# Routing, first gather and weight loads rescheduled in a fused retention and mixture-of-experts kernel

### What is the reference?

```python
for t in range(S):
    state = gamma[None, :, None, None] * state + np.einsum('bhd,bhe->bhde', k[:, :, t], v[:, :, t])
    y[:, :, t] = scale * np.einsum('bhd,bhde->bhe', q[:, :, t], state)
...
    for s in range(S):
        fresh_e = int(np.argmax(logits[b, s]))
        if s == 0 or local_gate[b, s] < 0.5:
            e = fresh_e
        else:
            e = prev_e if prev_e >= 0 else fresh_e
        prev_e = e
        ls = logits[b, s] - logits[b, s].max()
        p = np.exp(ls)
        p /= p.sum() + 1e-09
        h = np.maximum(x[b, s] @ w1[e], 0.0)
        out[b, s] = p[e] * (h @ w2[e])
```

### What was edited?

- The routing steps of a group in the attention loop stand later: `codes` at the start of the second step behind the group's last chunk and no longer at the end of the first, `cols` at that step's end, `rank` in the third step; VectorE's routing steps move with them and stand in other places among its work.
- The routing of the last two groups stands inside expert 0's first product. The steps that sort the experts and list overflow stand later.
- GpSimd scatters groups 0 and 1 in the loop, one step later than part of them was, and issues the first gather right behind its last decayed q; group 2's scatters follow the gather. GpSimd also splits two pieces of expert 0's second matrix.
- The four pieces of expert 0's first matrix are loaded ahead of chunks 4 to 7, and split at steps 4, 7, 9 and 10. A product waits for each split piece by itself.
- The identity is loaded once and copied by ScalarE, and no longer loaded four times. A table row has 528 elements and no longer 514.
- The second half of expert 1's weights is loaded behind the second gather.

```diff
-XW = DM + 2
+XW = DM + 16
...
+SPLIT_AT = (4, 7, 9, 10)
...
+POOL_PIECES = ((0, 1, 0), (0, 1, 1))
...
+        def low_no(s, half, p):
+
+            n = hi_no(s, half, p)
+            return n - sum(v <= (s, half, p) for v in POOL_PIECES)
...
             load_qk(1)
+            sp.dma_start(idr[:, :], ident_router[:, :]).then_inc(idr_in, 16)
             load_kv(1)
-            sp.dma_start(idw[:, :, :], ident_router.rearrange("p (n e) -> p n e", n=HP)).then_inc(cr_in, 16)
+            load_qk(2)
+            load_kv(2)
             sp.dma_start(cr[:, :], c_route[:, :]).then_inc(cr_in, 16)
-            for m in range(2, SLOTS):
-                load_qk(m)
-                load_kv(m)
+            load_qk(3)
+            load_kv(3)
             for m in range(SLOTS, NX):
+                if m < SLOTS + PIECES:
+                    load_piece(0, 0, m - SLOTS, slice(0, 1))
                 sp.wait_ge(y_done, m - SLOTS + 1)
                 load_qk(m)
                 load_kv(m)
-                if m % 2 == 1:
-                    load_piece(0, 0, m // 2 - 2, slice(0, 1))
             for p in range(PIECES):
                 load_piece(0, 1, p, slice(0, 1))
...
+                    sp.wait_ge(xg_in[1], 16)
...
+            def w_low(s, half, p):
+                at = slice(p * PIECE, (p + 1) * PIECE)
+                pool.wait_ge(w_hi_rdy, hi_no(s, half, p))
+                nc.gpsimd.tensor_tensor(w_lo[s % 2][:, half, at], raw[s % 2][:, half, at],
+                                        w_hi[s % 2][:, half, at].bitcast(fp32), ALU.subtract).then_inc(w_rdy_pool, 1)
...
-                for g, ms in enumerate(GROUPS):
-                    if ms[-1] + 3 == m:
-                        scatter_x(g, ms[0:2])
+                for g, ms in enumerate(GROUPS[:FIRST_PART + 1]):
                     if ms[-1] + 4 == m:
-                        scatter_x(g, ms[2:])
-                if m == NX - 1:
-                    scattered(range(GROUPS[FIRST_PART][-1] + 1))
-                    pool.wait_ge(xg_zero, 1)
-                    pool.wait_ge(dm, DMETA["first_idx"])
-                    gather_unit(0)
+                        scatter_x(g, ms)
+            scattered(range(GROUPS[FIRST_PART][-1] + 1))
+            pool.wait_ge(xg_zero, 1)
+            pool.wait_ge(dm, DMETA["first_idx"])
+            gather_unit(0)
             g = len(GROUPS) - 1
-            scatter_x(g - 2, GROUPS[g - 2][2:])
+            scatter_x(g - 2, GROUPS[g - 2])
+            w_low(0, 1, 0)
             scatter_x(g - 1, GROUPS[g - 1])
+            w_low(0, 1, 1)
             scatter_x(g, GROUPS[g])
             pool.wait_ge(dm, DMETA["static_idx"])
             scattered(range(GROUPS[FIRST_PART][-1] + 1, NX))
...
+            act.wait_ge(init, 1)
+            nc.scalar.activation(warm[:, :], ones_f[0:1, 0:1], ACT.Exp)
+            act.wait_ge(idr_in, 16)
+            nc.scalar.copy(idw[:, :, 0:P], ident.unsqueeze(1).to_broadcast([P, HP, P]))
+            nc.scalar.copy(idw[:, :, P:XL], idr[:, P:].rearrange("p (n e) -> p n e", n=HP)).then_inc(idw_ready, 1)
             for m in range(NX):
-                for g, ms in enumerate(GROUPS):
-                    if ms[-1] + 2 == m:
-                        keep_row(g)
                 if m > 0:
                     rows_out(m - 1)
                 for g, ms in enumerate(GROUPS):
                     if ms[-1] + 2 == m:
+                        keep_row(g)
                         exps(g)
-                if m >= 6 and m % 2 == 0:
-                    w_high(0, 0, m // 2 - 3)
+                if m in SPLIT_AT:
+                    w_high(0, 0, SPLIT_AT.index(m))
                 y_transposed(m)
             g = len(GROUPS) - 2
             x_high(0, 0)
             keep_row(g)
             rows_out(NX - 1)
             exps(g)
-            w_high(0, 0, PIECES - 1)
             w_high(0, 1, 0)
             keep_row(g + 1)
             exps(g + 1)
             w_high(0, 1, 1)
+            h_high(0, 0)
             w_high(0, 1, 2)
-            h_high(0, 0)
             w_high(0, 1, 3)
...
                 for g, ms in enumerate(GROUPS):
+                    if ms[-1] + 3 == m:
+                        route_c(g)
+                if m + 1 < NX:
+                    masked(m + 1)
+                if m == 2:
+                    dve.wait_ge(cr_in, 16)
+                    dve.wait_ge(idr_in, 16)
+                    V.tensor_copy(tri[:, :], tri_f)
+                    V.tensor_copy(base_b[:, :], base_row)
+                    V.tensor_copy(ident_b[:, :], ident).then_inc(init, 1)
+                for g, ms in enumerate(GROUPS):
                     if ms[-1] + 2 == m:
                         route_b(g)
+                if m in SPLIT_AT:
+                    w_low(0, 0, SPLIT_AT.index(m))
+                if m % NC < NC - 1:
+                    state(m)
+                for g, ms in enumerate(GROUPS):
+                    if ms[-1] + 1 == m:
+                        route_a(g)
+                for g, ms in enumerate(GROUPS):
                     if ms[-1] + 3 == m:
                         if g == FIRST_PART:
                             first_part()
                         route_d(g)
-                if m + 1 < NX:
-                    masked(m + 1)
-                if m == 0:
-                    dve.wait_ge(cr_in, 32)
-                    V.tensor_copy(tri[:, :], tri_f)
-                    V.tensor_copy(base_b[:, :], base_row)
-                    V.tensor_copy(ident_b[:, :], ident).then_inc(init, 1)
-                if m >= 6 and m % 2 == 0:
-                    w_low(0, 0, m // 2 - 3)
-                for g, ms in enumerate(GROUPS):
-                    if ms[-1] + 2 == m:
-                        route_c(g)
-                    if ms[-1] + 1 == m:
-                        route_a(g)
-                if m % NC < NC - 1:
-                    state(m)
             g = len(GROUPS) - 2
-            route_b(g)
             tile_meta(0, 0)
             x_low(0, 0)
+            route_b(g)
+            route_a(g + 1)
             route_c(g)
-            route_a(g + 1)
-            w_low(0, 0, PIECES - 1)
+            route_b(g + 1)
             route_d(g)
-            route_b(g + 1)
+            route_c(g + 1)
             h_sum(0, 0)
-            route_c(g + 1)
-            h_low(0, 0)
-            w_low(0, 1, 0)
             route_d(g + 1)
             static_idx()
+            h_low(0, 0)
             h_sum(0, 1)
-            w_low(0, 1, 1)
+            h_low(0, 1)
             w_low(0, 1, 2)
-            h_low(0, 1)
+            h_sum(0, 2)
+            h_low(0, 2)
+            w_low(0, 1, 3)
+            h_sum(0, 3)
+            h_low(0, 3)
             sort_a()
-            h_sum(0, 2)
-            w_low(0, 1, 3)
-            h_low(0, 2)
-            sort_b()
-            h_sum(0, 3)
             w_low(1, 0, 0)
-            h_low(0, 3)
-            over_a()
             w_low(1, 0, 1)
             tile_meta(1, 0)
             x_low(1, 0)
             y_rows(0, 0)
+            sort_b()
+            over_a()
             w_low(1, 0, 2)
             w_low(1, 0, 3)
-            over_b()
             for u in range(1, NU):
                 if u == 1:
                     h_sum(u, 0)
...
                     if u == 1 and i < 3:
                         h_sum(u, i + 1)
                     h_low(u, i)
-                    if u == 1 and i == 2:
+                    if u == 1 and i == 1:
+                        over_b()
+                    if u == 1 and i == 3:
                         over_c()
...
+            def split_wait(s, half, p):
+                if (s, half, p) in POOL_PIECES:
+                    pe.wait_ge(w_rdy_pool, pool_no(s, half, p))
+                else:
+                    pe.wait_ge(w_rdy, low_no(s, half, p))
+
             def up(u, between=None):
                 s, _, n = UNITS[u]
                 par = s % 2
                 pe.wait_ge(xl_done, downs(u))
-                pe.wait_ge(w_rdy, low_no(s, 0))
...
+                            if fb == 0:
+                                split_wait(s, 0, k)
...
-                if t == 0:
-                    pe.wait_ge(w_rdy, low_no(s, 1))
                 if k_ > 0:
                     pe.wait_ge(y_rdy, prev_y(k_, t))
                 else:
...
                 for k in range(KF):
                     if k % 2 == 0:
                         pe.wait_ge(hl_done, 4 * u + k // 2 + 1)
+                        if t == 0:
+                            split_wait(s, 1, k // 2)
...
                     qk(m + 1)
+                for g, ms in enumerate(GROUPS):
+                    if ms[-1] + 2 == m:
+                        codes(g)
                 if m > 0:
                     rows_and_logits(m - 1)
                 for g, ms in enumerate(GROUPS):
-                    if ms[-1] + 2 == m:
-                        cols(g)
+                    if ms[-1] + 3 == m:
+                        rank(g)
                 if m % NC > 0:
                     from_state(m)
```

(81 more changed lines are left out.)

### Where does the old version spend its time?

The page is one execution under the profiler, slowest core; times in us unless marked ns, Lnnn a source line. Parts: engine busy times, 40 slices in busy tenths (PEclk is TensorE's granted clock), DMA queues, the critical chain, the costliest instruction groups (busy, mean ns, idle before and its releaser), DMA issues.

```text
span 294.6 us, 5330 instructions
## 1 busy us (share of the span) xinstructions
PE 255.7 (87%) x2109; PEld 220.1 (75%) x2109; DVE 169.1 (57%) x360; ACT 106.7 (36%) x173; POOL 79.8 (27%) x69
## 2 busy tenths in 40 slices
PE   8599967967147698969999999999999999999990
PEld 3388856856146577959979979979978978989980
DVE  0425756875135996547646846746747747838311
ACT  0213331323135240253463553644534534536200
POOL 2444490660402243106002402402312212102111
PEclk9979997989757979998999999999999999999998
DMA  6979899794768030595356575584583593600000
GB/s 228 405 279 315 279 230 309 238 276 125 221 207 346 37 78 23 138 383 176 106 207 219 167 301 184 185 325 160 196 329 125 224 332 98 238 13 11 32 29 17
DMA packets 16666, 57.36 MB, mean 195 GB/s; under 512 B 2511, under 2 KB 2639, under 8 KB 16640
## 3 DMA queue, kind: packets, MB, share of 16 engines
q1 hardware_dynamic: 13248, 47.44, 47.3%
q0 software_dynamic: 3392, 9.57, 9.8%
HBM read 51.64 MB, written 6.73 MB: 198 GB/s over the span
## 4 chain that ended last, share of the span: by engine, by line
PE 72%; DVE 7%; issue 7%; DMA 6%; POOL 3%; ACT 2%; SPq 1%; POOLq 0%
PE ps L1210 27%; PE ps L1181 26%; PE ps L1177 4%; PE ps L1052 3%; DMA qkv_sb<-qkv 3%; PE ps L1041 3%; DMA x_gathered<-x_sorted,gather_idx_static 3%; PE ps L1161 2%; DVE w_lo L646 2%; PE ps L1089 2%; PE ps L1064 1%; ACT w_hi L522 1%; PE ps L1206 1%; POOL x_sorted L393 1%; PE ps L1074 1%
## 5 line engine op out<-in xcount | busy, mean ns | idle before, releaser
L646 DVE TENSOR_TENSOR w_lo<-w_raw,w_hi 128x1024 fp32r<-128x1024 f32 x64 | 78.5, 1238 | 13.2 <-ACT w_hi L522 13.2
L1181 PE MATMUL ps<-xT_split,w_hi 128*128 128x208 f32 (+3 forms) x448 | 77.0, 278 | 2.8 <-DVE xT_split L859 2.8
L1210 PE MATMUL ps<-w_hi,hT_split 128*128 128x512 f32 (+3 forms) x224 | 74.1, 402 | 0.7 <-DVE w_lo L646 0.7
L1181 PEld LDWEIGHTS ps<-xT_split,w_hi 128*128 128x128 f32 x448 | 69.7, 195 | 3.8 <-DVE xT_split L859 3.1
L522 ACT CAST w_hi<-w_raw 128x1024 fp32r<-128x1024 f32 x64 | 65.2, 1047 | 0.0
L1181 PE MATMUL ps<-xT_split,w_lo 128*128 128x208 f32 (+3 forms) x224 | 62.2, 278 | 0.0
L421 POOL DMA_INDIRECT out<-y_rows,scatter_idx x16 | 21.5, 1342 | 143.8 <-DVE y_rows L900 136.6
L1210 PEld LDWEIGHTS ps<-w_hi,hT_split 128*128 128x128 f32 (+3 forms) x224 | 40.4, 180 | 12.6 <-DVE w_lo L646 0.9
L1210 PE MATMUL ps<-w_lo,hT_split 128*128 128x512 f32 (+3 forms) x112 | 44.6, 398 | 0.0
L1181 PEld LDWEIGHTS ps<-xT_split,w_lo 128*128 128x128 f32 x224 | 43.6, 195 | 0.0
L544 ACT ACTIVATE hT_split<-ps 128x416 fp32r<-128x416 f32 (+3 forms) x28 | 13.8, 494 | 37.0 <-PE ps L1181 37.0
(11 more groups left out here) (146 smaller groups left out, 288.4 us busy)
## 6 DMA issues: line engine op xcount, KB each, us to landing
w_raw<-w SPq DMA_DIRECT2D x64, 512.0 KB, 5.6
qkv_sb<-qkv SPq DMA_DIRECT2D x24, 512.0 KB, 7.0
c_attn_sb<-c_attn SPq DMA_DIRECT2D x1, 512.0 KB, 5.6
c_attn_sb<-c_attn SPq DMA_DIRECT2D x1, 292.0 KB, 6.7
ident_and_w_router<-ident_router SPq DMA_DIRECT2D x1, 274.0 KB, 7.8
out<-y_rows,scatter_idx POOLq DMA_INDIRECT x16, 3.3
x_sorted<-x_rows_sb,slot POOLq DMA_INDIRECT x12, 9.1
x_gathered<-x_sorted,gather_idx_sorted POOLq DMA_INDIRECT x12, 5.7
```

The costliest lines, as they stand in the source:

```text
L646: V.tensor_tensor(w_lo[s % 2][:, half, at], raw[s % 2][:, half, at], w_hi[s % 2][:, half, at].bitcast(fp32), ALU.subtract).then_inc(w_rdy, 1)
L1181: last = MM(h_ps(u, i)[:, b, 0:n], w[par][:, 0, cols_], xs[:, u % 2, k, x, 0:n], start=(k == 0 and w is w_hi and x == 0), stop=(k == KD - ...
L1210: last = MM(d_banks[t][0:n, :], hT[:, k, x, at], w[par][:, 1, cols_], start=(k == 0 and w is w_hi and x == 0), stop=(k == KF - 1 and x == 1))
```

### What were the times without the change?

| | |
|---|---|
| time, median of 3 runs | 295.56 us (293.62 to 296.03) |
| profiled execution: time, span | 296.41 us, 294.6 us |
| busy: TensorE, VectorE, ScalarE, GpSimd | 255.7, 169.1, 106.7, 79.8 us |
| scatter of a chunk's rows, issue to landing | 9.1 us (median of 12) |
| weight piece, issue to landing | 5.6 us (median of 64) |
| TensorE's wait for the first gather | 8.8 us, once |

### Faster or slower?

New time over old: 0.9604, so faster.

The changed kernel takes 283.35 us (median of 4 runs, 283.14 to 284.31); beside it the kernel before took 295.79 us on the same chip. The ratio is 0.9604 (95% interval 0.9548 to 0.9660): 12.4 us less by the medians. The span of the profiled execution fell from 294.6 to 281.5 us.

The account below looks back on a forecast made before the run. TensorE, busy 152.78 of 152.80 us from 131.4 us on, sets the end; only its idle time before can move. 6.5 + 2.5 - 0.5 = 8.5 us off 295.56 gives about 287 us, range 282 to 293.

Parts of the forecast that it names:

- the sum of 8.5 us: Whole kernel: 6.5 us from earlier gathered rows plus 2.5 us before the first product, less 0.5 us inside it.
- The gathered rows come near 77 us and not at 83.8, 6.5 us gained: End of attention: first gather, held only by group 1's scatters (about 9 us each), issues near 69 us; 6.5 us gained.
- The waits for the routing codes go, since the routing stands a step later.: Attention loop: routing one step later takes 6.5 us of waits for the codes off TensorE, not all of it coming back.
- Pieces ahead of the chunks take time back, 2.4 us each.: Attention loads: each 512 KB weight piece ahead of the chunk loads costs 2.4 us of transfer at 221 GB/s.
- its way to a slower kernel: Four pieces starve the attention by 4 x 2.4 us, GpSimd splits delay the second gather 3 us: about 302 us; slower 0.08.
- 2.5 us less from the rows to the first product.: Between gathered rows and expert 0's first product: last split piece and part of the routing leave, 2.5 of 6.4 us.
- 0.5 us more inside the product and behind it.: Expert 0's first product: sorted-places wait goes, four routing steps enter, second gather may be awaited; together 0.5 us worse.

### Why was the prediction right, and where its sizes were off?

The forecast was faster, 287 us with 282 to 293, and the kernel took 283.35. Way and range held; the sum of 8.5 us was too small against 12.4 measured.

**The main cause** is the place of the first gather, as the forecast had it. In the changed kernel it is issued at 61.36 us instead of 75.85, its rows are there when TensorE comes to them at 69.58, and the wait of 8.8 us is gone. Before, it stood behind two scatters of group 2, for whose slots GpSimd idled 9.72 us. With this one thing put back the changed kernel took 295.65 us, the time of the kernel before (ratio 1.0003, 0.9957 to 1.0049): taken together, the other edits gain nothing that the runs can tell from zero while the gather is late. It is not the whole sum by itself: the kernel before with the gather moved and nothing else took 288.29 us, which is 7.1 of the 12.4 us. The other 5 us come from the remaining edits, and only on top of an early gather. Among these the two splits on GpSimd cost 3.75 us (279.60 us without them), so the others together are worth 8.7 us (288.29 to 279.60); no run shows how these divide.

**The bookkeeping** of the two profiles, from event to event up to the start of expert 1's first product (131.42 before, 118.25 after): rows transposed 14.23 us earlier (83.81 to 69.58); from there to the first product 3.43 us less (6.39 to 2.96); that product 1.75 us more (14.58 to 16.33); from its end to unit 1's product 0.09 less; unit 1's product 2.84 us more (8.22 to 11.06); the rest equal. The sum is 13.2 us, the difference of the spans (13.1).

**The gathered rows come near 77 us and not at 83.8, 6.5 us gained** (the difference is 6.8). Mechanism right, size wrong. The forecast took the landing of a scatter from the kernel before, 9.1 us, and put the gather's issue at 69 us. With the gather moved alone that is about what happened (issued at 71.92, rows at 75.40). In the whole change a scatter lands in 3.9 us, so the gather left at 61.36 and the attention's end, no longer the gather, set the moment. The forecast saw a row of 528 elements in the diff and gave it no term; with 514 put back alone the landing rose to 7.2 us and the gather left at 67.78. The time of that run, 285.99 us, is too close to the changed kernel's for a price.

**The waits for the routing codes go, since the routing stands a step later.** This step failed. Of 6.5 us, 4.3 remain, and with the routing steps put back at their old places the kernel took 283.97 us with 4.2 us of such waits. The longest wait that remains (3.3 us) ends when VectorE's last step of the codes ends, and that step ends with GpSimd's decayed q (57.95 + 1.98 and 58.60 + 1.29 us):

```profile
57.95 1.98 DVE L698 TENSOR_TENSOR keep_and_code<-fresh_expert,fresh 128x3 bf16<-128x3 f32 x1
58.60 1.29 POOL L400 TENSOR_TENSOR q_decayed<-qkv_sb,c_attn_sb 128x512 f32<-128x512 f32 x1
```

Before it was the same: this step took 1.88 us and ended at 63.58, GpSimd's decayed q at 63.53, where the same step for the group before took 0.17 us with GpSimd idle. No edit took these decays away from the codes, and no run moved them, so that they hold the step is read from the ends alone. In the longest wait before (4.2 us), VectorE began a split of a weight piece at 41.69 us, ahead of the routing step, after 1.49 us of idling for ScalarE's half of it; beside GpSimd's decays the split took 2.31 us, where others took 1.22, and the codes came out at 45.6.

Which edit ended the attention 5.1 us earlier (69.65 and not 74.71 us) is open. Some 2.5 us of it lie ahead of the second chunk's first product (17.81 and not 20.28), before any routing step: the first loads were there 0.9 us earlier, and the first chunk, in which TensorE never idled, took 4.32 us at a granted clock of 1.00 and not 5.86 at 0.71; in the kernel before with the gather moved alone, whose loop is the same, it took 4.71 at 0.91. From there on the attention took 54.43 us before and 51.84 in the changed kernel; 52.95 with the routing put back and 54.11 with the pieces put back, but also 53.80 with only the gather put back, which leaves the loop as it is. One profile of each kernel can't settle differences of 2 us here.

**Pieces ahead of the chunks take time back, 2.4 us each.** The forecast let this eat part of what the codes' waits gave, and four times it was its way to a slower kernel. It failed: in the changed kernel TensorE waits for a chunk's load only at the first chunk (0.6 us). The stretch from 13.5 to 40 us moved 347 GB/s, where 14.4 to 40 us had moved 297 before; with the pieces put back the attention was not shorter (it ended 2.0 us later), and the time stayed (282.63 us).

**2.5 us less from the rows to the first product.** It was 3.43. The last split piece had held the product for 2.1 us: with the gather moved alone this wait is still there with 2.0 us, and in the changed kernel it is gone.

**0.5 us more inside the product and behind it.** Right in sign, too small: 1.75 us in unit 0's product and 2.84 in unit 1's. The first part is the two splits given to GpSimd. The forecast priced them only as a delay of the last scatter. What they cost is VectorE's time: a routing step on 128x1 elements took 2.85 us and ended with the first split, TensorE waited 3.6 us for the one-hot rows behind it, and a second step took 2.26 us beside the second split. With these splits on VectorE the steps took 0.16 and 0.15 us, the product 11.68 us, and the kernel 279.60 us, 3.75 us less than the changed kernel. The Trainium skill, SBUF — State Buffer, section SBUF: two separate sides, says that VectorE and GpSimd share a port pair, that the one that starts first holds it for its whole instruction, and that a VectorE operation with two inputs in SBUF can be blocked so by a GpSimd operation that reads SBUF. The trace agrees: both long steps have two such inputs, and they end 0.03 and 0.04 us behind the splits, while two steps with one such input, beside the second split, took 0.14 and 0.16 us. One input is no safe sign, though: a step of the codes with one such input, on 128x3 elements, took 1.26 us in the attention and ended at 27.97, GpSimd's decayed q beside it at 27.94. The first long step's record begins 0.46 us ahead of the split's, so the starts don't show which of the two was first at the port.

Unit 1's product has two reasons that the rows show. TensorE waits 1.0 us in it for a step of the overflow list, for which it had not waited before. And its granted clock averages 0.85 there, where it was 1.00: from 99.2 to 102.5 us the products of 256 columns stand 0.21 us apart and not 0.12, the lower of the two levels (1.2 GHz). Both show again with the splits on VectorE (11.08 us, clock 0.85). With the pieces put back the clock stayed at 1.00 and the product took 9.82 us, 1.24 less, although TensorE had idled 1.8 us ahead of it in both; why the clock fell in one and not in the other is open.

### What carries over to other kernels?

When an engine's queue holds an early request (here a gather) behind a later wait (here the slots of a group that the request doesn't need), find the last thing it truly needs and issue it there; test it alone, for the move of one statement was worth 7.1 of the 12.4 us. Time saved upstream counts only as far as the next wait: with the rows transposed 0.7 and 3.35 us later, the kernel took the same time within 0.8 us (in the second case 1.24 us of that is the clock in unit 1's product). Work moved to an idle GpSimd is not free when VectorE has short steps on the path at that moment; in the trace, see whether such a step ends with a GpSimd operation.

### What did the hardware show that was not expected?

A GpSimd elementwise operation of 2.4 us made VectorE steps of 0.16 us last 2.85 and 2.26 us, and both ended with it; without it they took 0.16 and 0.15. The same form shows beside GpSimd's decays of 1.3 us, before the change and after it (1.88 and 1.98 us for a step of 0.17), where no run took the decays away. It goes the other way too: in the changed kernel, beside a VectorE split that ended at 47.39 us, a decayed k took 2.03 us, where it usually took 1.04.

Scatters of rows of 514 fp32 elements landed in 9.1, 10.1 and 7.2 us (medians of 12 in three kernels), those of 528 elements in 3.9, 4.3, 3.9, 5.3 and 3.8 us (five kernels). The one run that changed only the width went from 3.9 to 7.2; the 5.3 is that with the weight pieces late, so the width is not all. Why it matters was not tried further.
